# Attention over chosen experts on one core: in the last two cycles GpSimd weighs the third group of rows between the two halves of the split of z

**Profiler page.** How to read it: one execution, slowest core, us unless ns; L and a number is a source line. 1 busy time by engine, 2 the same in 40 slices (tenths; PEclk the granted TensorE clock), 3 DMA queues, 4 the chain that set the end, 5 groups by cost and what they waited for, 6 DMA issues and landing times.

```text
span 453.9 us, 8367 instructions
## 1 busy us (share of the span) xinstructions
PE 445.2 (98%) x2872; PEld 403.5 (89%) x2872; DVE 322.6 (71%) x669; ACT 220.0 (48%) x519; POOL 292.9 (65%) x391
## 2 busy tenths in 40 slices
PE   7999999999999999999999999999999999999997
PEld 6899888889888898988888888888999999999875
DVE  3556798777776667776776786748557888887963
ACT  2345737324524436541443245213436777777753
POOL 3663982997689499997866876650903255566650
PEclk9999999999999999999999999999999999999999
DMA  9999502123112113312231152020153543433214
GB/s 211 220 238 250 158 8 85 48 92 94 52 43 93 48 47 94 92 48 77 65 92 48 46 142 69 1 46 2 25 138 77 141 98 93 98 92 94 82 48 162
DMA packets 76521, 41.50 MB, mean 91 GB/s; under 512 B 48064, under 2 KB 70592, under 8 KB 76480
## 3 DMA queue, kind: packets, MB, share of 16 engines
q1 hardware_dynamic: 73824, 40.37, 33.0%
q10 hardware_dynamic: 2656, 0.60, 0.6%
HBM read 28.37 MB, written 3.15 MB: 69 GB/s over the span
## 4 chain that ended last, share of the span: by engine, by line
PE 84%; DVE 4%; POOL 3%; issue 3%; SPq 2%; ACT 2%; DMA 2%; POOLq 0%; DVEq 0%
PE ps L902 28%; PE ps L887 23%; PE ps L1007 8%; PE ps L1026 4%; PE ps L977 4%; PE ps L1041 4%; PE ps L1060 3%; PE ps L1084 2%; PE ps L751 2%; PE ps L764 2%; PE ps L741 2%; DMA raw_q<-in_q 2%; PE ps L771 1%; SPq L518 1%; POOL z_t_lo L719 1%
## 5 line engine op out<-in xcount | busy, mean ns | idle before, releaser
L1268 ACT ACTIVATE h_t_hi<-ps 128x384 fp32r<-128x384 f32 x64 | 31.4, 491 | 129.9 <-DVE ps L1600 69.0
L902 PE MATMUL ps<-w_hi,h_t_lo 128*128 128x512 f32 x192 | 76.2, 397 | 0.0
L902 PE MATMUL ps<-w_lo,h_t_hi 128*128 128x512 f32 x192 | 75.8, 395 | 0.0
L902 PE MATMUL ps<-w_hi,h_t_hi 128*128 128x512 f32 x192 | 75.3, 392 | 0.0
L640 POOL TENSOR_TENSOR w_lo<-raw_w,w_hi 128x512 fp32r<-128x512 f32 x32 | 45.2, 1437 | 43.7 <-ACT w_hi L1216 43.7
L704 POOL TENSOR_SCALAR a<-a,inv_den,weight 128x768 f32<-128x768 f32 (+5 forms) x48 | 34.0, 718 | 52.5 <-DVE inv_den L1841 26.6
L1581 DVE SCALAR_TENSOR_TENSOR h_t_lo<-ps,h_t_hi 128x384 fp32r<-128x384 f32 x64 | 35.6, 556 | 32.9 <-ACT h_t_hi L1268 32.9
L619 POOL TENSOR_TENSOR w_lo<-w_sum,w_hi 128x256 fp32r<-128x256 f32 x60 | 45.2, 763 | 2.5
L902 PEld LDWEIGHTS ps<-w_hi,h_t_lo 128*128 128x128 f32 x192 | 36.0, 187 | 7.7
L887 PE MATMUL ps<-xq_T_lo,w_hi 128*128 128x384 f32 x120 | 40.5, 338 | 0.0
L887 PE MATMUL ps<-xq_T_hi,w_hi 128*128 128x384 f32 x120 | 40.2, 335 | 0.2 <-DVE h_t_lo L1581 0.2
(11 more groups left out here) (183 smaller groups left out, 1191.8 us busy)
## 6 DMA issues: line engine op xcount, KB each, us to landing
raw_w<-in_moe_w_ch SPq DMA_DIRECT2D x64, 256.0 KB, 2.9
k_twice_hi<-pj_hi SPq DMA_DIRECT2D x32, 96.0 KB, 2.2
k_twice_lo<-pj_lo SPq DMA_DIRECT2D x32, 96.0 KB, 2.2
out_y<-out_sb SPq DMA_DIRECT2D x12, 256.0 KB, 2.0
raw_k<-in_k SPq DMA_DIRECT2D x7, 384.0 KB, 5.1
raw_q<-in_q SPq DMA_DIRECT2D x7, 384.0 KB, 5.5
raw_v<-in_v SPq DMA_DIRECT2D x7, 384.0 KB, 4.1
q_both<-pj_hi SPq DMA_DIRECT2D x16, 96.0 KB, 2.1
```

The lines of the kernel that those rows point to most:

```text
L902: mm = pe.matmul(acc_bank(tau), h_tile(a_, m, which)[:, u * P:(u + 1) * P], w2[b_][:, m % 2, part, :], start=(m % NG == 0 and which in ("1 ...
L1268: act.activation(h_tile("hi", m, part), part_bank(m, part), ACT.Relu).then_inc(s_hhi, 1)
```

**Timings so far.**

| | before |
|---|---|
| time, median of 3 runs | 454.8 us (454.71 to 455.45) |
| profiled execution: time, span | 455.67 us, 453.9 us |
| busy share of the span: TensorE, weight load, VectorE, ScalarE, GpSimd | 98%, 89%, 71%, 48%, 65% |
| granted TensorE clock | 1.0 throughout |
| GpSimd, cycle 6: two halves of the split, third group | 422.52 to 425.72, then 425.93 for 1.42 us |
| GpSimd, cycle 7: the same | 433.48 to 436.67, then 436.88 for 1.42 us |
| GpSimd, first group of cycle 7 | 427.73 for 1.41 us |
| TensorE, transposes of that group | start at 431.89 |

**Computes.**

```python
def _moe2_ref(x, w_gate, wq, wk, wv, wo):
    ...                                   # w: softmax weights of the two chosen experts of each row
    for e in range(E):
        q, k, v = x @ wq[e], x @ wk[e], x @ wv[e]          # 768 x 64 each
        scores = scale * (q @ k.transpose(0, 2, 1))
        scores = np.where(causal, -1000000000.0, scores)
        a = np.exp(scores - scores.max(-1, keepdims=True))
        a /= a.sum(-1, keepdims=True) + 1e-09
        ye = a @ v @ wo[e]
        for kk in range(K):
            mask = topk[:, :, kk] == e
            out += mask[..., None] * w[:, :, kk:kk + 1] * ye
```

**Modification.** From cycle 6 on, GpSimd does the first half of the split of z, then the third group of rows, then the second half of the split. The counts that its waits name follow: the third group waits for one half less of the split, the second half of the split waits until the third group is weighed, and VectorE's sum for the half 14 of z (of the last pair) waits for one count more of the split.

```diff
@@ weigh(g), GpSimd
                         if g >= 2 * G:
-                            pool.wait_ge(s_zlo, 2 * ((g - 2) // G))
+                            pool.wait_ge(s_zlo, 2 * ((g - 2) // G) - (g % G == 2 and g // G >= HALVES - 2))
@@ z_split(n), GpSimd
-                if top == 0:
-                    pool.wait_ge(s_weighed, min(2 * LAST, 2 * (G * (n // 2 + 1) + 2)))
+                if top == 0 or n // 2 + 1 >= HALVES - 2:
+                    pool.wait_ge(s_weighed, min(2 * LAST, 2 * (G * (n // 2 + 1) + 2 + top)))
@@ for c in range(HALVES), GpSimd
                 weigh(G * c + 1)
                 if c > 0:
                     z_split(2 * c - 2)
+                if 0 < c < HALVES - 2:
                     z_split(2 * c - 1)
                 weigh(G * c + 2)
+                if c >= HALVES - 2:
+                    z_split(2 * c - 1)
                 if c < HALVES - 1:
                     weigh(G * c + 3)
@@ z_add(n), VectorE
                 if n >= 2:
-                    dve.wait_ge(s_zlo, n - 1)
+                    dve.wait_ge(s_zlo, n if n == 2 * HALVES - 2 else n - 1)
```

**Outcome.** About level: a run takes 0.2% less time than it did.

| | before | after |
|---|---|---|
| median | 454.6 us (20 runs) | 453.67 us (20 runs) |
| ratio after / before | | 0.998, 95% interval 0.9971 to 0.999 |
| profiled execution: time, span | 455.67, 453.9 us | 453.85, 452.1 us |
| granted TensorE clock | 1.0 | 0.999 |

What follows compares the result with a forecast made beforehand. TensorE, busy almost without a break in the last stage, was taken as the bound. Its two stops, 0.69 + 0.86 = 1.55 us, less some 0.2 leave 1.35: 454.8 - 1.35 = 453.45 us, range 453.1 to 454.3.

Steps and rivals of the forecast that it cites:

- both stops: TensorE's waits before the third group's transposes in cycles 6 and 7, 0.69 and about 0.86 us; both to vanish whole.
- the upper bound: Everything lost at the third group's transposes, 0.69 us in cycle 6 plus 0.86 in cycle 7: at most 1.55 us gained.
- 0.2 us off: Into cycle 7, ScalarE's and VectorE's chain moves about 0.45 us, not 0.69; TensorE waits, losing some 0.2 us again.
- the later split: On GpSimd the delayed half ends near 428.1, pushing the next weighing about 0.5 us; nobody else wants it soon.
- The way to a slower kernel: Delayed split holds up the next weighing, then cycle 7's head transposes or VectorE's z sum: 455.6 us; slower, chance 0.03.

**Why the forecast had the right direction and one term too small.**

**The main cause.** The change made the kernel faster by 0.2% (454.6 to 453.67 us), because in cycle 7 GpSimd weighs the third group before the second half of the split and TensorE no longer stands in front of that group's transposes: the stretch around them shrank from 1.78 to 0.98 us, and with the new order in cycle 7 alone the time from the start of cycle 6's second transposes (the mark from here on; nothing ahead of it was changed) to the end was 0.84 us shorter (ratio 0.9978). The new order in cycle 6 alone gave 0.14 us by its trace and nothing clear of the noise by its times (ratio 1.0, 0.999 to 1.001).

**The forecast time was 453.45 us, and 453.67 were measured. Partly luck.** It was worked out from 454.8 us for the kernel before, whose median in the 20 runs of the comparison was 454.6. What the forecast is about is the gain: 1.35 us forecast, 0.93 measured.

**The forecast said that both stops would vanish whole. Right.** The stretch of 1.61 us around the third transposes of cycle 6 became 0.93 us and that of cycle 7 0.98 us; a stretch without a stop takes 0.92. In cycle 6 the third group's weighing, which began at 425.93 us in the trace before, was to start at about 425.0; it started at 423.83, which with the 0.89 us by which that execution was ahead is 424.72. That is earlier than forecast, since the addition for this group's inv_den took 0.46 us before and 0.17 us after: the z_t_hi of the split's second half no longer ran beside it.

**The forecast put the upper bound at 1.55 us, 0.69 and 0.86. Nearly right.** Measured at the two places: 0.68 and 0.80 us.

**The forecast took 0.2 us off because VectorE's and ScalarE's chain into cycle 7 would come only 0.45 us earlier. This is the step that failed, in its size.** The kind of loss was right: TensorE's first `output` matmul of cycle 7 did wait for z_sum, VectorE's sum at the end of that chain. The third transposes of cycle 6 started 0.42 us earlier, as forecast. But the chain came only 0.11 us earlier: the operation that takes the low part of the transposed third group (a_low_lo) started 4.03 instead of 4.14 us from the mark. So TensorE gave back 0.56 of its 0.68 us, where the term was 0.2. The reason is what the forecast left out when it asked who minds that half of the split running later: it looked for those who read its result, and not for those who run beside it. VectorE's addition for inv_den (two numbers per partition) now fell beside GpSimd's z_t_lo, the second instruction of the moved half of the split, and took 0.92 us (0.17 alone, and 0.42 before the change, when a weighing ran beside it), and a_low_lo stood behind it in VectorE's order. With that one addition replaced by a reduction, which took 0.15 us while GpSimd did the same z_t_lo, the chain moved as the forecast had it: a_low_lo started 3.66 us from the mark (0.48 us earlier than before the change, where the forecast had 0.45), TensorE gave back 0.21 us (its first `output` matmul at 8.36 instead of 8.83 us, against 0.68 won), and the time from the mark to the end was 1.28 us shorter than before, against the forecast 1.35. In the kernel before, the same replacement brought nothing (30.02 against 29.96 us), as VectorE waited for ScalarE there anyway. So 0.37 of the missing 0.4 us are the hold, by the traces with and without it (29.05 and 28.68 us); the times agree (ratios 0.998 and 0.9971), but their intervals overlap.

The Trainium skill, SBUF — State Buffer, Who interferes with whom, states that a `tensor_scalar` of VectorE can run in a mode that needs the port pair it shares with GpSimd, that then whoever comes second is blocked for the whole instruction of the other, and that `tensor_reduce` never contends on trn2. The traces here agree: the addition ended 0.03 us after GpSimd's instruction, and the reduction took 0.15 us beside the same instruction.

**The forecast said that the later split would delay cycle 7's first weighing by 0.5 us at no cost. Right as to the cost; the 0.5 us came about by luck.** From the mark it started at 427.33 - 423.05 = 4.28 us instead of 427.73 - 423.94 = 3.79, 0.49 us later. But what it waited for at the end was inv_den, which the held addition made late (the reciprocal ends at 427.17, the split had ended at 426.94). With the reduction in place of the addition it waited for the split and started 427.00 - 422.92 = 4.08 us from the mark, 0.29 us later than before the change. In the changed kernel it was finished at 428.74, and its transposes started at 430.53. The way to a slower kernel, that this delay reaches those transposes, didn't come about.

**What to carry to other kernels.**

When work is moved on GpSimd, look at two lists and not one: who reads its result, and which small VectorE operations it will now run beside. A 0.17 us operation can last as long as the GpSimd instruction beside it, and everything behind it in VectorE's order moves with it. A stop removed on the busiest engine is kept only as far as the chain that feeds its next wait moves too. In cycle 7, with no such wait behind it, nearly all of the 0.80 us was kept; in cycle 6 it was 0.12 of 0.68, and 0.47 once the hold was gone. And a wait can be there though a profile lists no idle time for it: compare the distance between two starts with that of the same work elsewhere.

**What the runs showed of the hardware.**

Not every VectorE operation on two numbers is held. The addition (TENSOR_SCALAR) is, where it starts while more than its own 0.17 us of an instruction of GpSimd are left. In the kernel before, on VectorE

```profile
424.19 0.46 DVE L1839 TENSOR_SCALAR inv_den<-den 128x2 f32<-128x2 f32 x1
...
426.94 0.42 DVE L1839 TENSOR_SCALAR inv_den<-den 128x2 f32<-128x2 f32 x1
...
435.18 0.17 DVE L1841 RECIPROCAL inv_den<-inv_den 128x2 f32<-128x2 f32 x1
```

and on GpSimd

```profile
425.93 1.42 POOL L704 TENSOR_SCALAR a<-a,inv_den,weight 128x512 f32<-128x512 f32 x2 [0.21 <-POOL z_t_lo L719]
...
435.06 0.51 POOL L716 TENSOR_SCALAR z_t_hi<-z_sum 64x384 fp32r<-64x384 f32 x1
```

The first addition ends at 424.65, just behind the z_t_hi that starts at 424.11 and takes 0.51 us; the second at 427.36, just behind the weighing (425.93 + 1.42 = 427.35). This was there to be read before the change: seven of the kernel's 24 additions take longer than 0.17 us, 0.20 to 0.46, and each ends 0.02 to 0.03 us behind a GpSimd instruction, five of them behind the z_t_lo of the first half of the split in cycles 1 to 5. An addition that starts at 434.97, 0.11 us ahead of the end of a z_t_lo, takes 0.17 us. The view counts the hold as busy time of VectorE, so no idle time points to it. The reciprocal at 435.18 starts and ends within GpSimd's z_t_hi (435.06 to 435.57) and takes its usual 0.17 us. Within the z_t_lo of the changed kernel with the reduction, the reduction takes 0.15 us and the reciprocal behind it 0.17 us.

Not every hold costs time. The change also holds the addition of the third group in cycle 7 (at 433.71, 0.40 us, behind the z_t_lo that ends at 434.08). With the new order in cycle 7 alone that addition takes 0.17 us, and TensorE's stretch around the third transposes is the same (0.99 us, changed kernel 0.98).
